# Row sums of the softmax written to PSUM, and a prologue in which w_out2 is loaded ahead of the values and split by halves

**Profile.** The page is one execution under the profiler, slowest core; times in us unless marked ns, Lnnn a source line. Parts: engine busy times, 40 slices in busy tenths (PEclk is TensorE's granted clock), DMA queues, the critical chain, the costliest instruction groups (busy, mean ns, idle before and its releaser), DMA issues.

```text
span 1529.4 us, 20744 instructions
## 1 busy us (share of the span) xinstructions
PE 1505.4 (98%) x7564; PEld 1241.7 (81%) x7564; DVE 925.3 (60%) x1351; ACT 447.7 (29%) x812; POOL 274.8 (18%) x286
## 2 busy tenths in 40 slices
PE   7899999999999999999999999999999999999999
PEld 5667878787778787877788888888889888888987
DVE  6778787888887878888753233433533524525423
ACT  3332232232322323223222232322222323223221
POOL 5858235053120110200000001002002010020000
PEclk9999999999999999999999999999999999999999
DMA  7743435253423332423111020473475465547532
GB/s 226 220 137 121 138 106 151 77 169 113 133 93 81 107 95 66 143 63 106 39 36 56 0 83 24 144 276 151 151 293 199 165 231 218 223 151 275 220 123 102
DMA packets 101533, 210.57 MB, mean 138 GB/s; under 512 B 45152, under 2 KB 49248, under 8 KB 101472
## 3 DMA queue, kind: packets, MB, share of 16 engines
q1 hardware_dynamic: 93024, 176.18, 34.1%
q0 software_dynamic: 8448, 33.56, 6.5%
HBM read 161.48 MB, written 48.23 MB: 137 GB/s over the span
## 4 chain that ended last, share of the span: by engine, by line
PE 93%; DVE 4%; ACT 1%; issue 1%; DMA 0%; POOL 0%; SPq 0%; ACTq 0%; DVEq 0%
PE ps L602 51%; PE ps L755 23%; PE ps L776 13%; PE ps L658 2%; PE ps L630 2%; ACT fr L858 1%; PE ps L617 1%; DVE att L1069 1%; DVE att L1084 0%; DVE att L1082 0%; PE ps L671 0%; PE ps L643 0%; DMA g<-in_moe_w 0%; DVE att L1120 0%; DVE att L1092 0%
## 5 line engine op out<-in xcount | busy, mean ns | idle before, releaser
L602 PE MATMUL ps<-fr 128*128 128x512 f32 x3648 | 864.3, 394 | 5.6 <-POOL fr L399 3.5
L602 PEld LDWEIGHTS ps<-fr 128*128 128x128 f32 x3648 | 678.3, 188 | 162.0 <-issue 14.4
L755 PE MATMUL ps<-fr 128*128 128x448 f32 (+1 forms) x1680 | 352.8, 370 | 0.9 <-issue 0.9
L755 PEld LDWEIGHTS ps<-fr 128*128 128x128 f32 x1680 | 315.1, 188 | 36.1 <-issue 2.0
L776 PE MATMUL ps<-fr 128*128 128x512 f32 x864 | 199.4, 389 | 0.0
L776 PEld LDWEIGHTS ps<-fr 128*128 128x128 f32 x864 | 162.2, 188 | 33.1
L1151 DVE TENSOR_TENSOR g<-g,ps 128x512 f32<-128x512 f32 x144 | 98.4, 684 | 126.9 <-ACT g L858 125.5
L858 ACT ACTIVATE att<-ps 128x448 f32<-128x448 f32 (+3 forms) x222 | 98.7, 460 | 247.5 <-PE ps L755 132.3
L858 ACT ACTIVATE g<-ps 128x512 f32<-128x512 f32 x152 | 90.6, 596 | 269.1 <-PE ps L602 269.1
L1146 DVE TENSOR_TENSOR fr<-g,fr 128x512 fp32r<-128x512 f32 x144 | 109.4, 760 | 89.9 <-ACT fr L858 89.9
L858 ACT ACTIVATE fr<-g 128x512 fp32r<-128x512 f32 x144 | 90.9, 631 | 196.3 <-DVE g L1151 196.3
(11 more groups left out here) (71 smaller groups left out, 873.9 us busy)
## 6 DMA issues: line engine op xcount, KB each, us to landing
fr<-w_w_sums_scratch SPq DMA_DIRECT2D x80, 896.0 KB, 6.2
fr<-w_w_out_split_scratch SPq DMA_DIRECT2D x40, 512.0 KB, 8.4
w_w_sums_scratch<-fr POOLq DMA_DIRECT2D x16, 896.0 KB, 4.1
att<-in_k SPq DMA_DIRECT2D x32, 288.0 KB
att<-in_q SPq DMA_DIRECT2D x64, 144.0 KB, 4.0
att<-in_v SPq DMA_DIRECT2D x32, 288.0 KB
y_scratch<-io SPq DMA_DIRECT2D x36, 256.0 KB, 2.3
io<-x_scratch SPq DMA_DIRECT2D x8, 1024.0 KB, 5.4
```

The source lines that it names most:

```text
L602: last = pe.matmul(dst, s_, m_, start=start and j == 0 and e == 0, stop=stop and j == len(terms) - 1 and e == 2)
L755: done = pe.matmul(dst, st, mv, start=i < 3 and j == 0 and e == 0, stop=j == 1 and e == 2, skip_group_check=True)
```

**Starting point.**

| | before |
|---|---|
| time, median of 3 runs | 1529.53 us (1525.42 to 1533.45) |
| profiled execution | 1531.12 us, its span 1529.4 us |
| mean granted TensorE clock | 0.998 |
| PE busy | 1505.4 us (98%) |
| DVE busy | 925.3 us (60%) |
| ACT busy | 447.7 us (29%) |
| POOL busy | 274.8 us (18%) |
| TensorE waits for POOL at L399 | 3.5 us, 2 times |
| TensorE waits for DVE at L1099 | 6.3 us, 3 times |

**Computes.**

```python
batch, n_heads, seq, head_dim = (8, 8, 576, 64)      # q, k, v
k_p = k.reshape(B, H, Sp, pool, D).mean(axis=3)      # pool = 8, Sp = 72
v_p = v.reshape(B, H, Sp, pool, D).mean(axis=3)
scores = scale * np.matmul(q, k_p.transpose(0, 1, 3, 2))
scores = scores - np.max(scores, axis=-1, keepdims=True)
attn = np.exp(scores)
attn = attn / (np.sum(attn, axis=-1, keepdims=True) + 1e-09)
x = np.matmul(attn, v_p)                             # turned to 4608 tokens x 512
h = x @ w_in                                         # 512 x 2048
x = np.maximum(0.01 * h, h) @ w_out                  # 2048 x 512
a, b = x @ w1, x @ w2                                # 512 x 1024 each
out = (a * b @ w3) @ w_out2                          # 1024 x 1024, 1024 x 512
```

**Modification.** It has three parts. The sums over the exponentials, 96x12 numbers for each pair, are written to spare columns of a PSUM bank, and the addition of 1e-9 reads them from there; before, both went through SBUF. In the prologue the DMAs of w_out2 are issued ahead of the DMA of the first values. And the split of w_out2 is done in eight halves of 512 columns where there were four blocks of 1024, with the first of them on ScalarE in front of the copies of the first w3 block, each fold waiting for its own half, and VectorE summing the first values behind the shift of the first scores where it did so in front of it.

```diff
--- before.py
+++ after.py
@@ -145,6 +145,9 @@
         FIRST, SECOND = 4, 6
 
         powers = ps[0:ROWS, SECOND:SECOND + 2, 0:U * SP].rearrange("p h (u c) -> p h u c", u=U)
+
+
+        power_sums = ps[0:ROWS, SECOND, U * SP:U * SP + 2 * U]
 
         W3T = STEPS - 6
         WO2 = STEPS - 4
@@ -253,7 +256,7 @@
             def some(n):
                 return [parts.pop(0) for _ in range(min(n, len(parts)))]
 
-            plan = [[("qk", 0), ("turn", 0), ("split", 0), ("split", 1), ("scores", 0)], *some(4),
+            plan = [[("qk", 0), ("split", 0), ("turn", 0), ("split", 1), ("scores", 0)], *some(4),
                     [("split", 2), ("split", 3)], *some(2), [("normalize", 0)], *some(2),
                     [("early_turn", 0, 0)], *some(2), [("early_turn", 0, 1)], *some(2),
                     [("pv", 0)], *some(2)]
@@ -395,10 +398,11 @@
                 pool.wait_ge(slot_ready, fill + 1)
 
             for n in range(4):
-                pool.wait_ge(wo2_high, n + 1)
-                pool.tensor_tensor(slots[:, WO2 + n, :, 1, :], early_block("w_out2", n)[0], slots[:, WO2 + n, :, 0, :],
-                                   ALU.subtract).then_inc(wo2_ready, 1)
-            pool.wait_ge(wo2_ready, 4)
+                for a in range(2):
+                    pool.wait_ge(wo2_high, 2 * n + a + 1)
+                    pool.tensor_tensor(slots[:, WO2 + n, a, 1, :], early_block("w_out2", n)[0][:, a, :],
+                                       slots[:, WO2 + n, a, 0, :], ALU.subtract).then_inc(wo2_ready, 1)
+            pool.wait_ge(wo2_ready, 8)
             load1(0, 0)
             load1(1, 1)
             with pool.Fori(0, W3T // 2) as i:
@@ -492,15 +496,15 @@
             sp.dma_start(raw_k[:, :, :], k_v[0:1, :, 0:2, :].rearrange("b p h n -> p (b h) n")).then_inc(first_keys, DMA)
             load_queries(0, 0, first_queries)
             load_early("w3", 0)
-            sp.dma_start(raw_v[:, :, :], v_v[0:1, :, 0:2, :].rearrange("b p h n -> p (b h) n")).then_inc(qkv_in, DMA)
             for n in range(4):
                 load_early("w_out2", n)
+            sp.dma_start(raw_v[:, :, :], v_v[0:1, :, 0:2, :].rearrange("b p h n -> p (b h) n")).then_inc(qkv_in, DMA)
             sp.wait_ge(first_keys, DMA)
             sp.wait_ge(first_queries, 2 * DMA)
             sp.sem_inc(qkv_in, 3 * DMA)
             for what, n, *more in start_plan():
                 if what == "split" and n < 2:
-                    sp.wait_ge(wo2_ready, n + 1)
+                    sp.wait_ge(wo2_ready, 2 * n + 2)
                     load_early("w3", n + 1)
                 if what == "turn" and 1 <= n < F2 // P - 2:
                     sp.wait_ge(w3_turned, n + 1)
@@ -679,8 +683,8 @@
                     pe.wait_ge(w3_ready, 2 * w + 2)
                     if w >= 4:
                         pe.wait_ge(fold_copied, w - 3)
-                if w == 0 and part % 2 == 0:
-                    pe.wait_ge(wo2_ready, part // 2 + 1)
+                if w == 0:
+                    pe.wait_ge(wo2_ready, part + 1)
                 w3t = slots[:, W3T + w % 2]
                 cols = slice((part % 4) * P, (part % 4 + 1) * P)
                 last = high_low([(w3t[:, part // 4, 0, cols], w3t[:, part // 4, 1, cols],
@@ -922,7 +926,8 @@
                 if what == "split":
                     buf, arrived, value = early_block("w_out2", n)
                     act.wait_ge(arrived, value)
-                    copy(slots[:, WO2 + n, :, 0, :], buf).then_inc(wo2_high, 1)
+                    for a in range(2):
+                        copy(slots[:, WO2 + n, a, 0, :], buf[:, a, :]).then_inc(wo2_high, 1)
                 if what == "turn":
                     act.wait_ge(w3_turned, n + 1)
                     if n >= 2:
@@ -1089,10 +1094,10 @@
 
                 flat = row_inv[:, :, :].rearrange("p h u -> p (h u)")
                 dve.wait_ge(exp_done, n + 1)
-                dve.tensor_reduce(row_sum[:, :].rearrange("p (h u) -> p h u", h=2), powers, AX_X, ALU.add
+                dve.tensor_reduce(power_sums.rearrange("p (h u) -> p h u", h=2), powers, AX_X, ALU.add
                                   ).then_inc(sum_ready, 1)
                 dve.wait_ge(sum_ready, 3 * n + 1)
-                dve.tensor_scalar(row_sum[:, :], row_sum[:, :], 1e-9, None, ALU.add).then_inc(sum_ready, 1)
+                dve.tensor_scalar(row_sum[:, :], power_sums, 1e-9, None, ALU.add).then_inc(sum_ready, 1)
                 dve.wait_ge(sum_ready, 3 * n + 2)
                 dve.reciprocal(flat, row_sum[:, :]).then_inc(sum_ready, 1)
                 dve.wait_ge(sum_ready, 3 * n + 3)
@@ -1179,14 +1184,14 @@
                         dve.wait_ge(w3_high, 2 * n + a + 1)
                         dve.tensor_tensor(slots[:, W3T + n % 2, a, 1, :], ps[:, FIRST + a, :],
                                           slots[:, W3T + n % 2, a, 0, :], ALU.subtract).then_inc(w3_ready, 1)
-                    if n == 0:
-                        pool_values(0)
                 if what == "qk":
                     copy_q(n)
                     if n:
                         pool_values(n)
                 if what == "scores":
                     shift(n)
+                    if n == 0:
+                        pool_values(0)
                 if what == "normalize":
                     normalize(n)
                 if what == "early_turn":
```

**Effect.** Change in run time: -0.45%.

| | before | after |
|---|---|---|
| median, measured side by side (6 runs each) | 1531.45 us (1525.42 to 1533.45) | 1521.98 us (1521.34 to 1522.68) |
| ratio, 95% interval | | 0.9955 (0.9934 to 0.9977) |
| profiled execution, its span | 1531.12 us, 1529.4 us | 1522.00 us, 1520.3 us |
| PE, DVE, ACT, POOL busy | 1505.4, 925.3, 447.7, 274.8 us | 1501.5, 917.6, 448.1, 275.8 us |

The median of before stands here over all six runs of that measurement. By the medians the kernel is 9.5 us faster, 0.62%; the ratio with its interval says 0.45% (0.23 to 0.66%).

A forecast was written before the change was run, and what follows sets the result against it. TensorE was taken to bound the kernel, never idling over most of the span, so the change could act only in the prologue; gains of 1.5, 3.5 and 2 us sum to 7 us, giving 1522.5 us as likeliest, range 1518 to 1528.

The forecast's parts named there:

- The start: Prologue: first fold at about 13.5 us instead of 15.12, GpSimd's last halves about 1.2 us earlier; TensorE gains 1.5 us.
- the clock: Behind the two long TensorE waits: shorter waits may keep the granted clock up, about 1.4 us each, 2 us counted.
- The long additions: Prologue additions of 1e-9, up to 2.33 us: reading PSUM ends the long ones, taking 3.5 us off TensorE's waits.
- The 0.45 us that the forecast took off besides: Prologue: middle one of 2.1, 0.45 and 1.0 us taken off three TensorE waits behind the addition of 1e-9.
- The other side: Prologue: values landing last delay the sums and next pair's loads; a stall near 10 us with lower clock gives 1538 us.

**Why the time came out as forecast, and which steps did not.**

**The total was met, in part by luck.** 1522.5 us were forecast, with 1518 to 1528 as the range, and 1521.98 us were measured. The terms added up to a gain of 7.0 us and 9.5 us came. That the time came within 0.5 us of the likeliest one is luck: the kernel before lay at 1531.45 us over six runs and not at the 1529.53 us that the sum started from. The range would have held either way. The start and the clock were sized too small, and the forecast took the starting point for more constant than it is.

**The start was mis-sized: 1.5 us forecast, 3.3 us in the profiled pair.** The forecast had the first fold at about 13.5 us, where it had been at 15.12 us, and the last halves of w_out2 on GpSimd 1.2 us earlier. The changed kernel began its first fold at 11.80 us, GpSimd's last subtraction ended 2.6 us earlier (20.28 against 22.92 us), and the first probabilities were turned at 21.13 us instead of 24.46 us. The first term missed in two places. The sum over the values was one: in the kernel before it held the shift of the scores up for 1.84 us (12.44 to 14.28 us), and with it exp, ScalarE's third and fourth block of w_out2 and GpSimd's last subtractions; behind the shift it holds up nobody, and these 1.8 us alone are more than the 1.2 us. The landing of w_out2 was the other. With its first copy in front of the copies of w3, the whole start hangs on that landing in a chain: ScalarE's copy of w_out2, its copies of the w3 block, VectorE's subtraction, the shift, exp, ScalarE's third and fourth block, GpSimd's last subtractions, the last folds. In all five traces of kernels with the halves and with the sum behind the shift the first fold began 3.05 to 3.06 us behind that copy, and the first turn of probabilities 12.3 to 12.4 us behind it. So a first fold at 13.5 us stands for a copy at about 10.4 us, an estimate from these traces; it began at 8.75 us, and in four other traces with w_out2 in front at 8.95 to 9.81 us. (The w3 block landed early in the profiled run too: its turn began at 7.76 us, 8.52 us before.) The start is therefore worth 2.0 to 3.3 us by the traces (21.13 to 22.14 us against 24.18 to 24.46 us for kernels with the old start), and the profiled pair has the upper end.

With the values' DMA put back in front of w_out2 the copy began at 11.32 us and the first turn at 23.63 us, 2.5 us later than in the changed kernel; the medians, 1523.54 and 1521.52 us, are of two chips, and the ratios to the kernel before, 0.9977 and 0.9976, do not show a difference. With the sum over the values in front of the shift too, GpSimd's last subtractions moved by another 1.8 us, TensorE lost another 1 us to a lower clock, and the median was 1527.26 us, 5.7 us above the changed kernel on the same chip. The halves give 0.8 us, between two traces whose w_out2 was copied at the same time (9.81 and 9.78 us). ScalarE's order alone, the first copy of w_out2 behind those of w3 with everything else as in the change, was not run.

**The long additions were sized right for the profiled pair: 3.5 us forecast, 3.7 us measured.** An addition of 1e-9 to 96x12 numbers takes 0.17 us by itself. With both operands in SBUF it waited for whatever instruction GpSimd was in: it ended at 43.89 us when GpSimd's subtraction ended at 43.86 us, and in the kernel with the new prologue alone at 40.05 us when GpSimd's copy ended at 40.02 us. In the profiled run of before eight of the 32 additions began while GpSimd was in an instruction, and all eight ended 0.03 us behind it. With the sums in PSUM eight began so, and none took over 0.168 us. TensorE's waits at the second and fourth pair fell from 3.74 and 2.24 us to 1.60 and 1.23 us; the third of its three waits, at the fifth pair, stayed (0.32 and 0.33 us). The 0.45 us that the forecast took off besides is not one of the three: it is a wait of the weight loads at the third pair. It was a loss all the same: from the turn of w3 in front of it to the product with the values TensorE took 6.08 us before and 5.55 us after. That is 2.1 + 1.0 + 0.5 us. PSUM on either side is enough: the addition reading SBUF and writing PSUM took 0.170 us in all 32 cases, seven of them begun beside GpSimd. The Trainium skill's page "SBUF — State Buffer", section "Who interferes with whom", says that VectorE in a two-port mode and GpSimd contend for one shared pair of SBUF ports, which whoever issues first holds for its whole instruction while the other is fully blocked; the trace agrees for GpSimd coming first, by the ends 0.03 us apart. The Trainium skill's page "VectorE: DVE Perf Modes", section "Mode 2×_2P", says that this mode, which reads one tensor through both ports, serves tensor_scalar and requires SBUF; the two kernels with one side of the addition in PSUM agree with that.

**The clock: 2 us forecast, 2.6 us in the profiled pair.** Behind the waits of 3.74 and 2.24 us the granted clock was 0.57 and 0.61, that is partly at the level of 1.2 GHz, and with the waits at 1.60 and 1.23 us it stayed at 1.00. From the turn of the second pair's probabilities to the next turn of w3 TensorE took 5.27 us before and 3.76 us after; from that of the fourth pair to the product with the values 5.04 and 3.98 us. That is 1.5 + 1.1 = 2.6 us. But a longer wait does not always bring it: with the new prologue alone a wait of 2.35 us left the clock at 1.00.

**What the forecast left out: the kernel before has no single time.** It took the stalls of one trace as a constant. They vary from run to run. In a second trace of the same kernel the second pair's addition began in the last 0.04 us of a GpSimd copy, 0.2 us ahead of the next subtraction, took 0.17 us, and that run took 1524.24 us where the first took 1531.12 us. Over 25 runs the kernel before ranged from 1522.27 to 1532.26 us with 8 above 1527 us; over 31 runs on another chip 11 were. The changed kernel stayed within 1519.60 and 1524.72 us in 16 runs. So the change removes 9.5 us in the first measurement and 3.4 us (1524.91 to 1521.52 us, ratio 0.9976, 0.9962 to 0.9990) in the second. Why five of the six runs of before beside the first measurement were above 1529 us, where 15 of these 56 were, is open: that many would be a rare draw from the same mixture.

**The main cause.** In the profiled pair TensorE was 9.68 us ahead at the end of the early pairs. 3.33 us of it are the earlier start, and the rest, 6.35 us, are the long additions: 3.7 us in which TensorE waited for them and 2.6 us of lower clock behind the waits, together 6.3 us. Against the second trace of before, in which the additions that TensorE waits for took 0.17 to 0.67 us, the changed kernel is 3.15 us ahead at the first turn and 3.79 us ahead after the last: there the start is nearly all. In both pairs some of the lead is gone at the end of the span (9.1 and 2.2 us); it still stood at the last normalization, where the starts are 771.6, 765.7 and 761.9 us, so it went in the second half of the kernel, which the change doesn't touch. What takes it there is open.

That the long runs go with the long additions is seen in two traces of before, and the run times bear it out. Leaving out the kernel with the values both loaded and summed in front, which loses time of its own at the start, five kernels had one side of the addition in PSUM: in 56 runs none took over 1526.41 us, while 19 of the 56 runs of before beside the experiments, and 4 of 10 with the new prologue alone, took over 1527 us. A late landing is a second source of long runs: in the second trace of the changed kernel one cost about 4 us. How much of the spread of before comes from such landings was not measured.

**The parts do not add in the medians.** The sums in PSUM alone gave 0.7 us (ratio 0.9987, 0.9968 to 1.0007), the prologue alone nothing (1.0004, 0.9985 to 1.0024), both together 3.4 us. The prologue alone starts 2.3 us earlier in its trace, but it keeps the additions that wait, and four of its ten runs were above 1527 us, as they may be with a start that meets GpSimd at another point. That these four runs had long additions was not seen, as only one run of it was traced: that part is argued.

**The other side did not come.** The risk named, with 1538 us that were not added up from rows, was that values which land last hold up the sums and the next pair. VectorE did wait 1.37 us for them, and the next pair's loads were issued at 17.55 us, ahead of the 17.80 us of before.

**What to carry to other kernels.**

A VectorE instruction of a few elements can last as long as the GpSimd instruction beside it: compare the longest of a group with its median (2334 and 170 ns here), look whether the ends fall together, and put one of its operands in PSUM. Where a stall depends on which of two engines comes 0.3 us sooner, one trace isn't the kernel's time: take several, and expect a change that removes it to narrow the spread as well as lower the median. In a prologue, follow the chain from the first landing and order the DMAs by it; work that nobody waits for, such as the sum over the values, goes behind the piece that exp hangs on.

**What was unexpected of the hardware.**

- With 288 KB in front of a 512 KB transfer that transfer's first use came 1.5 to 2.6 us later, and the same order gave uses 1.06 us apart from run to run (8.75 to 9.81 us).
- The clock's answer to a wait isn't the same each time: it stayed at 1.00 behind a wait of 2.35 us, and fell to 0.63 behind one of 2.26 us, where the queries of a pair landed late, and to 0.59 behind one of 1.82 us, where TensorE waited for GpSimd's split of w_out2. Waits of 1.21 to 1.73 us for the normalization left it at 1.00 in all the traces taken.
- Where the second pair's addition met GpSimd decided its length: begun 0.07 us after a subtraction had begun it took 2.29 us, begun 0.22 us before one it took 0.17 us. The shift of 0.29 us, with the waits and the clock behind it, goes with most of the 6.9 us between two runs of one kernel.
